# Mixed attention and two MLPs on one core: the attention stage with another split of its work over the engines

## What was changed

Only the attention stage is rewritten; `mlp_block` and the expert loops keep their instructions.

- Preamble: the scan over all 768 positions stays; everything behind it is computed by VectorE, for the first two chunks on 16 partitions and 256 positions, and for the four others on 64 partitions (one row for each chunk and head) and 128 positions. The gates for these rows are loaded a second time (l_f, l_i); the row maxima come from the scan's result by four transfers that ScalarE's queue starts (l_m), and the finished parts go into cum3 by three transfers of SyncE. GpSimd has no part in it.
- TensorE: the exponents of both g come first in a step, the scores of both g stand together, alternating between the two halves of the rows and between banks 2 and 3. The carried outputs are 8 products of 40 rows and 41 columns where they were 4 of 128 rows and 128 columns. The memory is 41 columns wide for each pair.
- ScalarE writes the decays of the queries in place in PSUM (bank 4) and their last column apart (eg_last), reads the key terms from ucol itself, and writes the high parts of the first ten weight pieces (`raw_hi`), one at the end of each step 0 to 9.
- GpSimd computes the weighted values (`weigh_values`) and the output gate (`gate_outputs`), and then in each of the steps 0 to 9 the low part of one piece. It splits the pieces 10 to 17, high and low, after the last gate.
- VectorE keeps the products pr, the decayed queries (now from PSUM), the memory and the normalisation.
- The steps are written out, without loops.

```diff
+HI_BY_ACT = 10
...
+                if t == 0:
+                    for x, i in ((l_f, 1), (l_i, 0)):
+                        sp.dma_start(x[:, :], gates[i][:, FIRST:S].rearrange("h (c t) -> h c t", t=P)).then_inc(late_gates_in, 16)
...
+            for part in range(3):
+                sp.dma_start(cum3[32 * part:32 * part + 2 * H, EARLY:NC], l_parts[:, part]).then_inc(late_cum_in, 16)
+            load_mlp_piece(0)
+            load_mlp_piece(1)
+            piece = 2
+            for n in range(4, STEPS):
+                load_queries(n)
+                load_values(n)
+                load_mlp_piece(piece)
+                piece += 1
             sp.dma_start(prob[:, :, :], probs.rearrange("(n p) e -> p n e", p=P)).then_inc(probs_in, 16)
...
-                nc.gpsimd.tensor_tensor(hi, src, zero, ALU.add).then_inc(piece_hi, 1)
+                if not by_act:
+                    nc.gpsimd.tensor_tensor(hi, src, zero, ALU.add).then_inc(piece_hi, 1)
...
+            def mlp_piece(i):
+                if i >= HI_BY_ACT:
+                    pool.wait_ge(raw_in[i % 2], mlp_at[i])
+                split_piece(mlp_pieces[i], i % 2, i, None, None, by_act=i < HI_BY_ACT)
+                pool.wait_ge(pieces_split, i + 1)
+            def weigh_values(n):
+                s, b = n % 4, n % 2
+                pool.wait_ge(nat_in[s], 16 * (n // 4 + 1))
+                pool.wait_ge(decay_ready, 2 * n + 2)
+                if n >= 2:
+                    pool.wait_ge(upd_ready, n - 1)
+                v = nat_s[:, s, DM:DM + H * V1].rearrange("p (j g v) -> p g j v", g=2, v=V1)
+                to = vw[:, b].rearrange("p (j g) v -> p g j v", g=2)
+                for g in range(2):
+                    done = nc.gpsimd.tensor_tensor(to[:, g], v[:, g], dec[:, b, g, :, P - 1:P].to_broadcast([P, PAIRS, V1]), ALU.mult)
+                done.then_inc(vw_ready, 1)
...
+            def gate_outputs(n):
+                b, at = n % 2, ((n % 2) * NC + n // 2) * XW
+                pool.wait_ge(quo_ready, n + 1)
+                nc.gpsimd.tensor_tensor(tok[:, at + DM:at + XW], quo[:, b, 2 * P:DM], tok[:, at + 2 * P:at + DM], ALU.mult).then_inc(rest_gated, 1)
+                pool.wait_ge(rest_gated, n + 1)
+                nc.gpsimd.tensor_tensor(tok[:, at:at + DM], quo[:, b, :], tok[:, at:at + DM], ALU.mult).then_inc(x_ready, 1)
+                pool.wait_ge(x_ready, n + 1)
+            pool.wait_ge(ogate_ready, NBLK)
+            weigh_values(0)
+            for n in range(STEPS):
+                if n + 1 < STEPS - 2:
+                    weigh_values(n + 1)
+                if n > 0:
+                    gate_outputs(n - 1)
+                if n < 10:
+                    mlp_piece(n)
+            gate_outputs(STEPS - 1)
+            for i in range(10, NMLP):
+                mlp_piece(i)
...
+            def exponents(n, g):
...
+                    pe.wait_ge(late_cum_in, 48)
+                if n > 0:
+                    pe.wait_ge(decay_ready, 2 * n + (g - 1))
...
+                    last = nc.tensor.matmul(ps_e[g][:, j * P:(j + 1) * P], sel_h[0:80, b * H + 2 * j + g, :], cum3[0:80, c, 0, :],
+                                            start=False, stop=(j == PAIRS - 1))
+                last.then_inc(exps_ready, 1)
...
+            def scores(n):
+                s = n % 4
+                pe.wait_ge(qk_in[s], 32 * (n // 4 + 1))
+                if n > 0:
+                    pe.wait_ge(probs_ready, 2 * n)
+                for j in range(PAIRS):
+                    for g in range(2):
+                        rows = slice(ODD * g, ODD * g + D)
+                        last = nc.tensor.matmul(ps_s[g][:, j * P:(j + 1) * P], qk_s[rows, s, 1, j, :], qk_s[rows, s, 0, j, :],
+                                                start=True, stop=True)
                 last.then_inc(scores_ready, 1)
...
+            def carried_outputs(n):
...
+                    pe.wait_ge(mem_ready, n - 1)
...
+                    pe.wait_ge(ot_copied, n)
                 for p in range(PAIRS):
-                    nc.tensor.matmul(ps_ot[:, p * P:(p + 1) * P], mem[:, b, p, :], qd[:, b, p, :], start=(p == 0), stop=False,
-                                     skip_group_check=True)
-            def own_outputs(n, s, b):
+                    for g in range(2):
+                        rows = slice(ODD * g, ODD * g + D)
+                        nc.tensor.matmul(ps_ot[ODD * g:ODD * g + V1, p * P:(p + 1) * P], mem[rows, b, p, :], qd[rows, b, p, :],
+                                         start=(p == 0), stop=False, skip_group_check=True)
...
+            def step(n):
+                more = n + 1 < STEPS
+                if more:
+                    exponents(n + 1, 0)
+                    exponents(n + 1, 1)
+                carried_outputs(n)
+                if not more:
+                    turn_x(1)
+                own_outputs(n)
+                if more:
+                    scores(n + 1)
+                    query_exponents(n + 1)
+                if n < STEPS - 2:
+                    update(n)
+                elif more:
+                    turn_x(0)
+                else:
+                    turn_x(2)
+                    turn_x(3)
+                if n == 0:
+                    pe.wait_ge(late_u, 1)
+                    nc.tensor.transpose(ps_n[:, EARLY * 2 * H:NC * 2 * H], l_i[:, :], ident[0:LATE, 0:LATE]).then_inc(late_u_turned, 1)
...
+                    pe.wait_ge(mem_ready, STEPS - 2)
+                    pe.wait_ge(x_ready, 2 * TPB - 1)
...
-                    h = 2 * j + g
-                    last = nc.scalar.activation(dec[:, b, g, j, :], ps_e[g][:, j * P:(j + 1) * P], ACT.Exp, bias=ub[:, b, h:h + 1])
...
-                act.wait_ge(mem_ready, n + 1)
...
-                        x_hi(1)
+                if n >= 2:
+                    act.wait_ge(mem_ready, n - 1)
+                by_pair = ps_q[:, :].rearrange("p (a t) -> p a t", a=PAIRS)
+                nc.scalar.activation(eg_last[:, n % 2], by_pair[:, :, P - 1:P], ACT.Exp).then_inc(last_ready, 1)
+                act.wait_ge(last_ready, n + 1)
+                nc.scalar.activation(ps_q[:, :], ps_q[:, :], ACT.Exp).then_inc(eg_ready, 1)
...
+            def raw_hi(i):
+                src, hi = mlp_hi(i)
+                act.wait_ge(raw_in[i % 2], mlp_at[i])
+                nc.scalar.copy(hi, src).then_inc(piece_hi, 1)
+            def step(n):
+                more = n + 1 < STEPS
+                if more:
+                    decays(n + 1, 0)
+                    decays(n + 1, 1)
+                else:
+                    x_hi(1)
+                act.wait_ge(ot_ready, n + 1)
+                nc.scalar.copy(ot[:, n % 2].rearrange("p a t -> p (a t)"), ps_ot[:, :]).then_inc(ot_copied, 1)
+                if more:
+                    query_decays(n + 1)
+                if n < HI_BY_ACT:
+                    raw_hi(n)
...
+            def probabilities(n, g):
+                b = n % 2
...
                 dve.wait_ge(decay_ready, 2 * n + (g + 1))
                 nc.vector.tensor_tensor(pr[:, b, g].rearrange("p h t -> p (h t)"), dec[:, b, g].rearrange("p h t -> p (h t)"), ps_s[g][:, :],
...
+                dve.wait_ge(qk_in[s], 32 * (n // 4 + 1))
                 dve.wait_ge(eg_ready, n + 1)
-                nc.vector.tensor_tensor(qd[:, b], qk_s[:, s, 0], eg[:, b], ALU.mult).then_inc(qd_ready, 1)
...
+                    dve.wait_ge(mem_clear, 1)
                 dve.wait_ge(upd_ready, n + 1)
                 for p in range(PAIRS):
-                    last = nc.vector.scalar_tensor_tensor(mem[:, b, p, :], mem[:, b, p, :], eg[:, b, p, P - 1:P], ps_u[:, p * P:(p + 1) * P],
+                    last = nc.vector.scalar_tensor_tensor(mem[:, b, p, :], mem[:, b, p, :], eg_last[:, b, p, :], ps_u[:, p * V1:(p + 1) * V1],
                                                           ALU.mult, ALU.add)
...
+            def step(n):
+                more = n + 1 < STEPS
+                if more:
+                    probabilities(n + 1, 0)
+                    probabilities(n + 1, 1)
+                else:
+                    x_lo(1)
+                if n < STEPS - 2:
+                    update_memory(n)
+                if more:
+                    decayed_queries(n + 1)
+                if n == 0:
...
+                    normalise(n)
+                if n == STEPS - 2:
```

More of the change, by code:

```diff
@@ L409, in turn_outputs @@
                 for p in range(PAIRS):
[L410 removed]
+                    last = nc.tensor.transpose(ps_n[:, p * P:(p + 1) * P], ot[:, n % 2, p, :], ident)
                 last.then_inc(num_ready, 1)
[L413 to L436 removed]
@@ L643, in x_hi @@
                 nc.scalar.copy(xx_tiles[:, i // TPB, 0, :, at], turned).then_inc(xh_ready, 1)
-            decays(0, 0, 0)
-            query_decays(0, 0)
-            decays(0, 0, 1)
-            with act.Fori(0, STEPS // 4 - 1) as cc:
-                steps(cc, True)
-            steps(STEPS // 4 - 1, False)
+            decays(0, 0)
```

(25 more changed lines are left out.)

424 lines of the change are left out of this document (182 added, 242 removed).

## The computation

```python
m_new = np.maximum(f_gate[:, :, t] + m, i_gate[:, :, t])
f_stab = np.exp(f_gate[:, :, t] + m - m_new); i_stab = np.exp(i_gate[:, :, t] - m_new)
C = f_stab[:, :, None, None] * C + i_stab[:, :, None, None] * np.einsum('bhd,bhe->bhde', vt, kt)
n = f_stab[:, :, None] * n + i_stab[:, :, None] * kt
y[:, :, t] = sigmoid(o_gate[:, :, t]) * (C @ qt) / np.maximum(np.abs(n . qt), 1.0)
```

## Baseline

| | us |
|---|---|
| median of 3 runs | 681.66 |
| lowest and highest | 680.31, 690.4 |
| the profiled execution: own time | 684.82 |
| the profiled execution: span from first to last instruction | 682.9 |

### Its profile

The page is one execution under the profiler, slowest core; times in us unless marked ns, Lnnn a source line. Parts: engine busy times, 40 slices in busy tenths (PEclk is TensorE's granted clock), DMA queues, the critical chain, the costliest instruction groups (busy, mean ns, idle before and its releaser), DMA issues.

```text
span 682.9 us, 9905 instructions
## 1 busy us (share of the span) xinstructions
PE 656.8 (96%) x3702; PEld 563.2 (82%) x3702; DVE 267.6 (39%) x449; ACT 165.0 (24%) x326; POOL 186.8 (27%) x151
## 2 busy tenths in 40 slices
PE   3998999999999999999899999999999999999998
PEld 1786778788878888888699998999899998989987
DVE  9779997433362224222413222232231222313222
ACT  5244344222232223222311121111111111111111
POOL 6834687000781000000680003820028300000000
PEclk9599786999999999999999999999999999999999
DMA  8155443000131000000130000310003000001011
GB/s 267 63 161 165 143 133 90 1 1 0 47 92 32 1 0 0 0 0 0 53 102 15 0 0 28 92 50 0 0 15 96 27 0 0 0 0 38 0 38 38
DMA packets 19283, 30.59 MB, mean 45 GB/s; under 512 B 3296, under 2 KB 12128, under 8 KB 19264
## 3 DMA queue, kind: packets, MB, share of 16 engines
q1 hardware_dynamic: 19264, 30.33, 14.9%
HBM read 28.36 MB, written 1.97 MB: 44 GB/s over the span
## 4 chain that ended last, share of the span: by engine, by line
PE 85%; DVE 11%; issue 2%; ACT 1%; DVEq 0%; ACTq 0%
PE bank L481 45%; PE bank L566 8%; PE bank L564 8%; PE bank L565 8%; PE bank L517 4%; PE bank L523 4%; PE bank L520 2%; PE bank L364 2%; DVE qd L753 1%; PE bank L384 1%; DVE pr L742 1%; DVE vw L748 1%; DVE tok L786 1%; DVE mem L758 1%; PE bank L392 1%
## 5 line engine op out<-in xcount | busy, mean ns | idle before, releaser
L481 PE MATMUL bank<-xx,wab 128*128 (+1 forms) x960 | 236.4, 395 | 0.3 <-DVE xx L767 0.3
L481 PEld LDWEIGHTS bank<-xx,wab 128*128 128x128 f32 x960 | 178.3, 188 | 40.2 <-DVE xx L767 0.6
L868 DVE SCALAR_TENSOR_TENSOR act_l<-bank,act_h 128x512 fp32r<-128x512 f32 x96 | 66.3, 691 | 242.6 <-ACT act_h L679 242.6
L679 ACT ACTIVATE act_h<-bank 128x512 fp32r<-128x512 f32 x96 | 57.5, 599 | 288.2 <-PE bank L481 288.2
L303 POOL TENSOR_TENSOR wab<-raw,zeros 128x768 fp32r<-128x768 f32 (+2 forms) x32 | 41.9, 1311 | 204.2 <-PE bank L523 120.7
L481 PE MATMUL bank<-xx,ex 128*128 x384 | 95.4, 393 | 0.0
L481 PEld LDWEIGHTS bank<-xx,ex 128*128 128x128 f32 x384 | 70.9, 189 | 12.9
L828 DVE TENSOR_TENSOR prod<-prod,bank 128x512 f32<-128x512 f32 x36 | 24.8, 688 | 106.4 <-PE bank L481 106.4
L564 PE MATMUL bank<-ex,act_h 128*128 128x320 f32 x192 | 59.7, 311 | 3.3 <-DVE act_l L868 3.3
L566 PE MATMUL bank<-ex,act_l 128*128 128x320 f32 x192 | 59.9, 312 | 0.0
L565 PE MATMUL bank<-ex,act_h 128*128 128x320 f32 x192 | 59.8, 311 | 0.0
(11 more groups left out here) (114 smaller groups left out, 745.8 us busy)
## 6 DMA issues: line engine op xcount, KB each, us to landing
raw<-w SPq DMA_DIRECT2D x16, 320.0 KB, 2.9
raw<-w SPq DMA_DIRECT2D x16, 256.0 KB, 2.6
nat_s<-nat SPq DMA_DIRECT2D x12, 324.0 KB, 4.2
qk_s<-qk SPq DMA_DIRECT2D x24, 160.0 KB
raw<-w SPq DMA_DIRECT2D x16, 128.0 KB, 2.7
tok<-o_gate SPq DMA_DIRECT2D x3, 640.0 KB, 5.8
raw<-w_out SPq DMA_DIRECT2D x6, 320.0 KB, 4.2
raw<-w_a SPq DMA_DIRECT2D x4, 384.0 KB, 8.4
```

What stands on the lines that cost most here:

```text
L481: last = nc.tensor.matmul(psum, a, b, start=start and i == 0, stop=stop and i == len(passes) - 1)
L679: nc.scalar.activation(act_h[:, f % 2, :], bank[f % 4][:, :], ACT.Relu).then_inc(hh_ready, 1)
L868: nc.vector.scalar_tensor_tensor(act_l[:, f % 2, :], bank[f % 4][:, :], 0.0, act_h[:, f % 2, :].bitcast(F32), ALU.max, ALU.subtract).then_ ...
```

## Forecast, written ahead of the run

TensorE bounds clean old steps; GpSimd-delayed VectorE work and low clock lengthen others. New: 19.0 + 11 x 6.0 + 4.5 = 89.5, + 7.0 + 2.0 = 98.5 us, 23.9 earlier; from median 681.66, 658 us (647 to 678).

## Measured

Faster: a run takes 3.7% less time than it did.

| | before | after |
|---|---|---|
| median | 685.08 us (4 runs, 680.31 to 690.4) | 659.79 us (4 runs, 656.72 to 663.16) |
| profiled execution, its span | 684.82, 682.9 us | 661.66, 659.8 us |
| mean granted clock, profiled execution | 0.963 | 0.974 |
| first carried outputs | 27.19 us | 18.56 us |
| last carried outputs | 118.38 us | 93.80 us |

The ratio is 0.963, with a 95% interval of 0.9529 to 0.9731: the new kernel is faster, by 3.7%. The forecast was 658 us (647 to 678), and for the profiled execution 660.9 us. The 658 had been taken from a median before of 681.66; the median before is now 685.08, so the medians lie 25.3 us apart where 23.9 had been forecast.

What follows compares the result with a forecast made beforehand.

Steps and rivals of the forecast that it cites:

- eleven steps at full clock: Attention steps after the first carried outputs: 6.0 us each, set by the loop through VectorE.
- lower clock: TensorE at 1.2 GHz: first two steps slow, 7.0 us, plus 2 us for between half a later fall and one.
- last step and conversions: End of attention: last carried and own outputs 1.85, three times three transposes 1.5, two conversions 1.15; 4.5 us.
- first up product: Start of the first MLP: near 98 us, 23.9 us earlier than the old kernel's 122.4.
- What bounded the old steps: Old attention steps: TensorE bounds clean ones at 6.23 us; GpSimd-delayed VectorE operations and low clock add 1.8 us on average.
- The start: Preamble: ScalarE comes last, carried outputs at 19.0 us; four transfer starts counted as nothing, late chunks up to 3 us.
- The loop: Scores, VectorE's products, memory and decayed queries, then TensorE's outputs: 6.0 us against TensorE's 5.15, so TensorE waits 0.85 us.
- Pairs of rows: TensorE's alternating row groups overlap: both halves' scores 1.08 us (bounds 1.08 to 2.16), carried outputs 0.95 (0.95 to 1.90).
- The rival that the halves don't overlap: Second rival: carried outputs alone add 10.5 us, 668 us; scores too add another 12, 680 us; chance 0.11.
- Weights: Eight pieces split after the last gate, 28 us, stay hidden in the first MLP block with some 7 us to spare.
- The clock: First two steps at 1.2 GHz, 3.5 us more each, plus 2 us later; rival with half the steps slow: 669 us, 0.12.
- One of the prediction's own signs of being wrong: In the attention steps: granted clock at 0.5 for more than 20 us would show the prediction wrong.

Runs made afterwards that it cites:

- the filling products: Changed kernel plus twelve 512-column matmuls, results unread, where TensorE idled in step 0: 652.38 us, 0.9595 of the old kernel.
- the earlier key terms: Changed kernel with twelve matmuls and decayed queries first, plus late key terms' transposes and VectorE copy moved to step 0's start: 645.87 us, 0.9461.
- the last one: Changed kernel with twelve matmuls, decayed queries first, late key terms moved earlier, and all high parts on GpSimd: 644.11 us, 0.9427 of the old kernel.

## Looking back

### Why the prediction was right

By its own terms, in us:

| term | forecast | measured |
|---|---|---|
| first carried outputs | 19.0 | 18.56 |
| eleven steps at full clock | 11 x 6.0 = 66.0 | 10 x 5.82 + 5.17 = 63.4 |
| lower clock | 7.0 + 2.0 | 10.39 + 9.74 + 9.19 - 3 x 5.82 = 11.9 |
| last step and conversions | 4.5 | 4.68 |
| first up product | 98.5 | 98.47 |

The sum is right to 0.03 us, and that is luck: two of its terms were off by 2.6 and 2.9 us in opposite directions. So is the 658 in part, since the median before moved by 3.4 us after it had been worked out.

- **What bounded the old steps.** Right: the old kernel without GpSimd's pieces has no disturbed step and full clock from the second step on. This part, read from the earlier trace rows, holds 18.5 us.
- **The start.** Right in the main: TensorE's longest wait there is for ScalarE, 1.11 us until 17.42. Its four transfer starts did show, 1.75 us for two and 1.25 for the other two (5.04 to 8.07 us), 3.0 us in all and so nearly twice the 1.6 given as their upper bound; but casts of constants went on beside them, the last sigmoid waited 1.20 us for its data in any case, and ScalarE was ready for its decays at 14.61 us, as it had been at 14.66 before. The late chunks' operations kept VectorE until 17.3 us, though, with its first product (17.23) and the decayed queries (17.83) behind them; for these TensorE then waited another 0.52 us, so VectorE and not ScalarE was last by that much. No run undid the preamble alone: that these 8.6 us are its work is read from the traces of before and after.
- **The loop.** Right that it bounds the step, as shown by the step with unpaired scores (longer by just what the scores took) and by the one with qd first (shorter, and no wait). Its size was 0.18 us too large: from the first pr to the carried outputs it was 59.52 - 56.91 = 2.61 us, where 1.36 + 0.75 + 0.68 and hand-offs had been counted. The wait was 0.42 and not 0.85 us, because the loop was 0.18 shorter and TensorE's own sum 0.19 longer, 5.34 instead of 5.15 (own outputs 1.00 instead of 0.90, carried outputs 1.00 instead of 0.95, scores 1.10 instead of 1.08); of the 0.48 that lie between the two, 0.42 show as the wait.
- **Pairs of rows.** Right in the choice of 1.08 us for the scores of both halves (1.10), wrong in the bound: without pairs they take 1.64, not 2.16. The rival that the halves don't overlap would thus have cost half as much for the scores. For the carried outputs the Trainium skill's page TensorEngine Tiling (Array Packing), Restrictions and Gotchas, has it that different row tiles cannot access the same PSUM bank at the same time. The trace does not bear out the 0.95 us that this would have cost in each step: sixteen records on two row tiles, written to different partitions of one bank, took 1.00 us (53.70 to 54.70), where the prediction had estimated 1.90 for one after the other. No run had them one after the other, so the true price of that is not known.
- **Weights.** Right that nothing waits for them. From the first up product on the new kernel is 0.8 us longer than the old one, and its low stretch there is 3.4 us longer (6.8 and 3.4), which alone costs more. What I had not seen is that the high parts on ScalarE make GpSimd wait, 20.6 us in the stage, and buy nothing.
- **The clock.** Right that the first two steps are slow and that the loop's wait brings no later fall; wrong in the count, three instead of two, 11.9 us instead of 9.0. It was the largest error and the least founded term. The reason given for it, TensorE's idle time around 16 us, is borne out as far as it goes: with that time filled the clock held until 26.4 us. An addition of 2 us for a fall later on, which did not come, happened to cover part of it. One of the prediction's own signs of being wrong came true here: the granted clock was at 0.50 for 27.3 us of the steps, where it had allowed 20. And the term is no fixed size: the four executions of the new kernel have mean granted clocks from 0.972 to 0.984.

What stays open is why the clock came back only at 47.2 us though TensorE was busy for 25.84 of the 27.30 us, and why nearly the same code had it back at 38.7 us in another profile (the one with the high parts on GpSimd). Also open is how much of the start's gain the filling products and the earlier key terms bring apart from each other; the latter was not tried alone. Nor was the split of the carried outputs undone alone.

### What to carry to other kernels

Look for operations of VectorE with both inputs in SBUF beside a busy GpSimd, and move them or put them behind what the next engine waits for: such operations cost 0.06 to 0.25 us in a step with slack behind them and 1.8 us at the end of the stage. When a loop over two engines bounds a step, order each engine's work by who waits for it; one swap of two blocks brought 0.48 us a step, nearly as much as alternating the scores between row tiles (0.54). And keep TensorE from idling just ahead of a long stage: twelve useless products took less than they gave back, since each step at the lower clock costs 3.9 us.

### What the runs showed of the hardware

- Beside a busy GpSimd, VectorE operations with both inputs in SBUF took 2.11 us instead of 0.49 (the output gate), up to 1.68 instead of 0.31 (the weighted values) and 1.96 instead of 0.68 (the old kernel's decayed queries). Those with one input in PSUM kept their times: pr took 684 ns with GpSimd idle (the old kernel without it) and 684 with GpSimd busy (the new one), and the new kernel's decayed queries 680.
- A stretch at the lower clock can be long though TensorE hardly rests: 27.3 us with 25.84 busy, at a granted clock of 0.50.
- The same wait need not have the same effect. With the filling products TensorE waited 1.91 us for ucol until 24.90 us and was at 1.2 GHz from 26.4 us on; with the decayed queries first as well, step 0 still waited for it, 1.93 us until 25.44, and the clock stayed at 2.4 GHz. What tells the two apart is open.
- Eight fp32 products of 40 rows (sixteen records) took 1.10 us when the row tile changed with each, and 1.64 when it changed once.
- At the start of the experts, between 295 and 339 us, nine of the eleven profiles have a low stretch of 3.4 or 6.8 us (the old kernel from 335.6 to 339.0, the new one from 310.0 to 316.9); the one with the scores not paired and the last one have none. In all eleven TensorE waits 3.25 to 3.28 us there for VectorE's act_l, and the nine falls begin within 1 us of the end of that wait:

```profile
311.01 0.63 PE L632 MATMUL bank<-ex,act_h 128*128 128x320 f32 x1 [3.28 <-DVE act_l L962]
```

No edit here touches that place; a stretch of 6.8 us costs 3.4, so this makes part of the scatter between executions, and the wait itself is the same 3.3 us in every kernel. What tells the nine from the two is open.
